# Attention scores in blocks of 32 keys on eight tiles of the TensorE array

**Profiler page.** One profiled execution on the slowest core, in us unless ns is written; L12 is line 12 of the kernel. 1 busy time (PEld: TensorE's weight loads), 2 busy tenths in 40 slices (PEclk: granted clock), 3 DMA queues, 4 the chain that ended last, 5 costly groups with the idle time before them and its releaser, 6 DMA issues.

```text
span 867.2 us, 14939 instructions
## 1 busy us (share of the span) xinstructions
PE 859.4 (99%) x5749; PEld 706.7 (81%) x5749; DVE 573.9 (66%) x933; ACT 336.1 (39%) x572; POOL 226.1 (26%) x252
## 2 busy tenths in 40 slices
PE   9999999999999999999999999999999999999997
PEld 7888888888888888888888888888888888888876
DVE  8898677766776776555355676667775557655545
ACT  6743233333333333333344444436333335333332
POOL 2243335323352333232561410206030006000000
PEclk9999999999999999999999999999999999999999
DMA  9656345534352433310322111100400000200002
GB/s 270 190 150 168 96 127 122 124 84 121 74 130 68 133 104 90 96 50 1 146 73 73 73 37 37 73 0 1 138 9 0 1 1 1 73 1 1 1 0 73
DMA packets 76524, 65.31 MB, mean 75 GB/s; under 512 B 49232, under 2 KB 65456, under 8 KB 76464
## 3 DMA queue, kind: packets, MB, share of 16 engines
q1 hardware_dynamic: 73392, 58.99, 25.1%
q10 hardware_dynamic: 3072, 5.51, 1.7%
HBM read 50.85 MB, written 13.63 MB: 74 GB/s over the span
## 4 chain that ended last, share of the span: by engine, by line
PE 99%; issue 0%; DVE 0%; ACT 0%; POOL 0%; ACTq 0%; POOLq 0%
PE bank L1335 8%; PE bank L1354 8%; PE bank L1358 8%; PE bank L1355 8%; PE bank L1336 7%; PE bank L1337 7%; PE bank L1599 7%; PE bank L1600 7%; PE bank L1598 7%; PE bank L1577 7%; PE bank L1579 7%; PE bank L1578 7%; PE bank L1392 2%; PE bank L1411 2%; PE bank L1422 2%; PE bank L1400 1%
## 5 line engine op out<-in xcount | busy, mean ns | idle before, releaser
L1028 DVE TENSOR_TENSOR g_lo<-g,g_hi 128x512 fp32r<-128x512 f32 x188 | 150.9, 804 | 94.8 <-ACT g_hi L756 94.7
L756 ACT CAST g_hi<-g 128x512 fp32r<-128x512 f32 x188 | 116.8, 621 | 246.4 <-PE bank L1358 112.3
L1023 DVE SCALAR_TENSOR_TENSOR g<-g,bank 128x512 f32<-128x512 f32 x96 | 65.9, 687 | 119.0 <-ACT g L748 118.1
L748 ACT ACTIVATE g<-bank,half 128x512 f32<-128x512 f32 x96 | 66.2, 689 | 137.1 <-PE bank L1337 136.7
L1354 PE MATMUL bank<-g_hi,w_hi 128*128 128x512 f32 x288 | 112.7, 391 | 0.0
L1358 PE MATMUL bank<-g_hi,w_lo 128*128 128x512 f32 x288 | 112.1, 389 | 0.0
L1355 PE MATMUL bank<-g_lo,w_hi 128*128 128x512 f32 x288 | 112.1, 389 | 0.0
L1335 PE MATMUL bank<-x_hi,w_hi 128*128 128x512 f32 (+1 forms) x282 | 111.8, 396 | 0.0
L1336 PE MATMUL bank<-x_lo,w_hi 128*128 128x512 f32 (+1 forms) x282 | 110.0, 390 | 0.0
L1337 PE MATMUL bank<-x_hi,w_lo 128*128 128x512 f32 (+1 forms) x282 | 109.8, 390 | 0.0
L1599 PE MATMUL bank<-g_lo,w_hi 128*128 128x512 f32 x276 | 107.6, 390 | 0.0
(11 more groups left out here) (204 smaller groups left out, 1484.7 us busy)
## 6 DMA issues: line engine op xcount, KB each, us to landing
x<-w SPq DMA_DIRECT2D x15, 768.0 KB, 4.2
unit_in<-rk_fm SPq DMA_DIRECT2D x21, 448.0 KB, 4.7
unit_in<-rkv_tm SPq DMA_DIRECT2D x20, 288.0 KB, 4.8
unit_in<-rkv_tm SPq DMA_DIRECT2D x40, 144.0 KB, 4.7
unit_in<-w_fm SPq DMA_DIRECT2D x22, 226.2 KB, 4.4
x_saved<-x ACTq DMA_DIRECT2D x6, 768.0 KB, 5.9
x<-x_saved SPq DMA_DIRECT2D x6, 768.0 KB, 5.9
passing<-tmp SPq DMA_DIRECT2D x16, 256.0 KB, 2.0
```

Source lines behind the costliest of these rows:

```text
L756: nc.scalar.copy(g_hi[:, p, :], g[:, p, :]).then_inc(ghi_done, 1)
L1028: nc.vector.tensor_tensor(g_lo[:, p, :], g[:, p, :], g_hi[:, p, :].bitcast(f32), ALU.subtract).then_inc(glo_done, 1)
```

**Timings so far.**

- time, median of 3 runs: 869.21 us (868.94 to 869.52)
- the profiled execution's own time: 868.96 us
- its span, first to last instruction: 867.2 us
- TensorE matmul (PE) busy: 859.4 us, 99%
- TensorE weight load (PEld) busy, overlaps PE: 706.7 us, 81%
- VectorE (DVE) busy: 573.9 us, 66%
- ScalarE (ACT) busy: 336.1 us, 39%
- GpSimd (POOL) busy: 226.1 us, 26%
- chain that ended last: PE 99%; the score matmuls (L1392) 2%
- granted TensorE clock, mean: 1.000

**Computes.**

```python
for t in range(S):
    kt, vt, rt, wt = (k[:, :, t], v[:, :, t], r[:, :, t], w[:, :, t])
    cur = np.einsum('bhd,bhe->bhde', u[None] * kt, vt)
    y[:, :, t] = np.einsum('bhd,bhde->bhe', rt, state + cur)
    state = wt[:, :, :, None] * state + np.einsum('bhd,bhe->bhde', kt, vt)
# x: y as (3072, 384)
x = moe(x, w_in, w_out)      # h = x @ w_in;  (h * relu6(h + 3) / 6) @ w_out, d_ff = 2048
x = moe2(x, w_in, w_out)     # h = x @ w_in;  (h * sigmoid(h)) @ w_out
```

**Modification.** The score block is cut into four blocks of 32 keys per head instead of two of 64; each block is multiplied by the queries from its first token on only. With two heads in two row halves this uses eight array tiles of 64 rows and 32 columns. For the turned pairs the four blocks stand in reverse order (`turned_round`) instead of two halves swapped, and the token loads, the mask, the diagonal and the transposed keys follow: five transfers instead of three, four selects per mask instead of two, five selects per diagonal instead of three, and five transposes instead of three.

```diff
+QUARTERS = range(0, C, Q)
+TM_LOADS = 16 * (1 + len(QUARTERS))
...
+        def turned_round(at):
+            return C - Q - at
...
                 sp.dma_start(tm[:, :, 0:DM // 2], tokens[:, :, 0:DM // 2]).then_inc(tm_loaded[m], 16)
-                sp.dma_start(tm[0:ODD, :, DM // 2:], tokens[ODD:C, :, DM // 2:]).then_inc(tm_loaded[m], 16)
-                sp.dma_start(tm[ODD:C, :, DM // 2:], tokens[0:ODD, :, DM // 2:]).then_inc(tm_loaded[m], 16)
+                for to in QUARTERS:
+                    at = turned_round(to)
+                    sp.dma_start(tm[to:to + Q, :, DM // 2:], tokens[at:at + Q, :, DM // 2:]).then_inc(tm_loaded[m], 16)
...
             def own_diagonal(b, a, c):
-                for heads, tokens, base in ((slice(0, 4), slice(0, C), 0), (slice(4, 8), slice(ODD, C), 0), (slice(4, 8), slice(0, ODD), ODD)):
-                    count = tokens.stop - tokens.start
-                    last = nc.gpsimd.affine_select(out=a_sb[:, heads, tokens], in_=own[:, heads].unsqueeze(2).to_broadcast([P, 4, count]),
-                                                   compare_op=ALU.is_equal, fill=0.0, base=base, pattern=[[0, 4], [1, count]],
+                nc.gpsimd.affine_select(out=a_sb[:, 0:4, :], in_=own[:, 0:4].unsqueeze(2).to_broadcast([P, 4, C]),
+                                        compare_op=ALU.is_equal, fill=0.0, base=0, pattern=[[0, 4], [1, C]], channel_multiplier=-1)
+                for at in QUARTERS:
+                    last = nc.gpsimd.affine_select(out=a_sb[:, 4:8, at:at + Q], in_=own[:, 4:8].unsqueeze(2).to_broadcast([P, 4, Q]),
+                                                   compare_op=ALU.is_equal, fill=0.0, base=turned_round(at), pattern=[[0, 4], [1, Q]],
                                                    channel_multiplier=-1)
                 last.then_inc(diag_done, 1)
...
                         nc.vector.transpose(turned[:, 0:2, :], unit_keys[b % 2][:, 0:2, :])
-                        nc.vector.transpose(turned[:, 2:4, 0:ODD], unit_keys[b % 2][:, 2:4, ODD:C])
-                        nc.vector.transpose(turned[:, 2:4, ODD:C], unit_keys[b % 2][:, 2:4, 0:ODD]).then_inc(keys_turned, 1)
+                        for at in QUARTERS:
+                            last = nc.vector.transpose(turned[:, 2:4, at:at + Q], unit_keys[b % 2][:, 2:4, turned_round(at):turned_round(at) + Q])
+                        last.then_inc(keys_turned, 1)
...
-            def scores_by_quarters(rk, banks):
-                early, late, every = slice(0, ODD), slice(ODD, C), slice(0, C)
+            def scores_by_eighths(rk, banks):
                 for i in (0, 2, 1, 3):
-                    for q in range(2):
-                        rows = slice(ODD * q, ODD * q + D)
-                        for to, keys, queries in ((early, early, every), (late, late, late)) if i < 2 else ((early, late, late), (late, early, every)):
-                            last = nc.tensor.matmul(banks[q][to, i * C + queries.start:i * C + queries.stop], rk[rows, 1, i, keys], rk[rows, 0, i, queries],
+                    for at in QUARTERS:
+                        to = at if i < 2 else turned_round(at)
+                        for q in range(2):
+                            rows = slice(ODD * q, ODD * q + D)
+                            last = nc.tensor.matmul(banks[q][to:to + Q, i * C + at:i * C + C], rk[rows, 1, i, at:at + Q], rk[rows, 0, i, at:C],
                                                     start=True, stop=True)
```

More of the change, by code:

```diff
@@ L596, in _ @@
             pool.wait_ge(turned_later, 1)
[L597 to L602, removed]
+            for at in QUARTERS:
+                nc.gpsimd.affine_select(out=later_of[at:at + Q, 1, :], in_=later_of[at:at + Q, 1, :], compare_op=ALU.is_gt, fill=0.0,
+                                        base=-turned_round(at), pattern=[[1, C]], channel_multiplier=-1).then_inc(turned_later, 1)
+            pool.wait_ge(turned_later, 1 + len(QUARTERS))
             def first_products(b):
@@ L623, in own_products @@
                 rk, w, tm = units[m]
-                pool.wait_ge(tm_loaded[m], 48 * taken(b, c))
+                pool.wait_ge(tm_loaded[m], TM_LOADS * taken(b, c))
                 pool.wait_ge(masked, 2 * a)
@@ L828, in attention @@
                     if k == MIDDLE:
-                        middle_kept(b, a, tm[:, 2, :], tm_loaded[b % 2], 48 * taken(b, c))
+                        middle_kept(b, a, tm[:, 2, :], tm_loaded[b % 2], TM_LOADS * taken(b, c))
                     if k == KEEP:
@@ L1131, in attention @@
                         dve.wait_ge(diag_done, a + 1)
-                        dve.wait_ge(turned_later, 3)
-                        dve.wait_ge(scores_full, 2 * B + 4 * (a - B + 1))
+                        dve.wait_ge(turned_later, 1 + len(QUARTERS))
+                        dve.wait_ge(scores_full, 2 * B + 2 * len(QUARTERS) * (a - B + 1))
                         nc.vector.tensor_copy(mask_ready[:, :], half[:, :])
@@ L1435, in attention @@
                     if k == SCORES:
-                        scores_by_quarters(rk, banks)
+                        scores_by_eighths(rk, banks)
                     if k == OUTER:
                         pe.wait_ge(masked, 2 * a + 2)
-                        pe.wait_ge(tm_loaded[b % 2], 48 * taken(b, c))
+                        pe.wait_ge(tm_loaded[b % 2], TM_LOADS * taken(b, c))
                         pe.wait_ge(keys_moved[b % 2], 64 * taken(b, c))
```

**Effect.** Change in run time: +0.24%.

The changed kernel takes 871.12 us (median of 12 runs, 870.28 to 871.97), the kernel before in the same comparison 869.10 us: ratio 1.0024, 95% interval 1.0016 to 1.0032. It is slower by 2.0 us. The forecast was 867.7 us.

A forecast was written before the change was run, and what follows sets the result against it. TensorE, 99% busy, was taken to bound the kernel; each score block would fall from 0.83 to about 0.77 us, 0.06 to 0.1 less, over 20 blocks 1.2 to 2 us, giving 867.7 us, range 866.3 to 875.

The forecast's parts named there:

- work on the other engines has slack: Five selects and five transposes per unit instead of three, five token transfers instead of three: claimed to add no time.
- only the length of the 20 score blocks: TensorE's score matmuls: each block claimed 0.06 to 0.1 us shorter, over 20 blocks 1.2 to 2 us.
- columns set a block's length: Score block on TensorE: columns per tile fall from 384 to 320, 0.645 us to 0.54 us.
- 0.84 ns per column and record: Score matmuls: 277 ns for 128 columns against 223 for 64, so 54 ns per 64 columns; every matmul has two records.
- some 0.19 us of start and drain: Old score block: the rest of its 0.83 us beyond 0.645 us of columns, taken as start, switch and drain.
- the 0.77 forecast: Changed score block: 0.54 us of columns, about 0.04 more for unhidden loads, and start and drain: about 0.77 us.
- the first 0.1 us of a block (8 ns per instruction): Old block's start: four matmuls and eight loads under way in 0.1 us, read as 8 ns per instruction.
- the 26 ns per record later on: Old block's later records: one per 26 ns, a pace claimed to come from the columns.
- strongest way to the other side: Score block: TensorE starts in order, can't feed eight tiles; 885 us at 26 ns, 873 at 8; slower given 0.30.
- the likeliest case: Whole kernel: shorter score blocks make it faster, 867.7 us, chance of faster 0.42.

**Why the prediction was wrong.**

The prediction said: TensorE bounds the kernel here, work on the other engines has slack, and only the length of the 20 score blocks (the score matmuls of one unit, 16 before and 32 after, two records each) counts. This was right. With the score block alone put back to four tiles of 64 columns, and all other edits kept (five token transfers, more selects and transposes), the kernel took 868.97 us against 868.86 us before. And the measured loss, 871.12 - 869.10 = 2.0 us, is that of 20 blocks of 931 ns instead of 831.

It said that columns set a block's length: 0.84 ns per column and record on each tile, plus some 0.19 us of start and drain. As a bound for a block that nothing else holds up this was right too: with half of the changed matmuls, 160 columns per tile, a block took 443 ns; the other half's columns would add 267 ns, 0.71 us in all (an estimate from these two), which is even less than the 0.77 forecast.

The step that failed was that the other 32 records would come at the pace of their columns; for their supply the sum had nothing. That was read from the first 0.1 us of a block (8 ns per instruction) and from the 26 ns per record later on, "but there the columns explain the pace", both in the old block with its 32 records. The main cause of the loss is that **TensorE holds only some 32 matmul records with their loads in the making, and takes in the next ones as the oldest end**. The changed block has 64. In its trace records 1 to 32 start within 277 ns, and then a hole follows: record 33 starts at 320 ns, record 34 at 429, and the first record of the 18th matmul at 437, although its tile had nothing to do from about 0.3 us on. Against an unhindered block of 0.71 us the hole costs 0.22 us, against the old block 0.10.

That a place comes free when the oldest record ends is read from that 18th matmul, since record 34 proves nothing: it is the second record on the tile of record 33, whose 128 columns (107 ns) end at about 429 by themselves. The second record of the block's first matmul ends at 403 ns in the changed order, and the weight load of the 18th matmul starts at 434. With short matmuls first it ends at 246 ns, and the 18th matmul's load starts at 277, although the 17th matmul's second record comes only at 357. Both times the load starts 31 ns behind the old record's end. With a semaphore count (the increment that tells VectorE that scores are done) on every matmul, so also on the first, the two loads start at 460 and 302 ns, some 25 ns later; in the short-first order all starts ahead of the 18th matmul's stay within 1 ns or so. So what holds a place is the whole time from a record's start to its end and its count, 0.19 to 0.29 us for a record whose columns take 0.03 to 0.11 us. The ends are modelled by the profiler; the starts are measured.

Four kinds of evidence hold this up, each with a number:

- Number of records alone, without the new tiles: the kernel before with each 128-query score matmul issued as two of 64, 48 records instead of 32 and the same columns, took 870.86 us against 868.86; its block 954 ns instead of 831, of which the short records themselves explain some 12 (an estimate).
- The edge: exactly 32 records took 443 ns; two matmuls more, on two different tiles, made it 769 ns, where their columns alone would make it 630.
- Order: the same 32 matmuls with short ones first took 762 ns per block (868.2 to 868.5 us), grouped by block 1191 ns (876.21 us), as changed 931 ns. A fixed price per record can't do that. The gain of the short-first order is what the limit asks for. The loss of the order grouped by block is not shown to be: its 17th matmul, on a tile not used before, started at 500 to 505 ns, though the block's first matmul had ended by 403.
- A wrong reading that fell with it: the average of 11.6 ns per record, (0.93 - 0.19) / 64, looks like an issue rate. It is the mean of 7 ns (the first eight records), a hole, and 17 ns per matmul.

The prediction's strongest way to the other side was near the truth in kind and not in size. It had TensorE start in order and unable to keep eight tiles fed, priced as a uniform rate: 885 us at 26 ns per record, 873 us at 8 ns per instruction. The measured 871.12 us lies inside the range given (866.3 to 875), but the likeliest case, 867.7 us and faster, had the wrong sign.

The Trainium skill, page "TensorE: Matmul & The Clock Gate" (the specification table at its head), gives TensorE a queue of 64 with a partial reorder window. By that figure a matmul record and its load take two places, and 32 pairs fill it (an estimate worked out from the page's figure); the traces agree, with the edge between 32 and 36 records and the jump from 277 to 320 ns in the start of records 32 and 33. The page doesn't say when a place comes free; that a record keeps it until it and all older ones have ended is inferred from the starts of the 18th matmul's load in the two orders, with few and with many counts.

What stays open: the exact number of places (a block of 33 or 34 records wasn't tried), what held the 17th matmul in the order grouped by block, and a single wait at the end of the loop over steps, 0.51 us in the changed kernel ("issue": it waited for nothing that the profile shows) and absent in the one before. It came in some kernels with the long program (0.3 us more in one run of the short-first order, none in its repeat). The page of the changed kernel has 53 instruction transfers instead of 40, but so has the repeat without the wait, so fetching instructions alone doesn't explain it; the cause wasn't tested. In the profiled execution of that repeat the shorter blocks came through in full: 15.4 us for the 20 instead of 16.6, span 865.9 instead of 867.2. In the medians of the two runs (868.47 and 868.20 against 868.91 us) 0.4 and 0.7 us of the 1.4 are seen; where the rest goes is not shown.

The wait in the timeline of the changed kernel, at TensorE's first matmul behind the loop:

```profile
269.25 0.49 PE L1341 MATMUL bank<-x_hi,w_hi 128*128 x1 [0.51 <-issue]
```

**What to carry to other kernels.**

Before cutting fp32 matmuls finer, to skip masked work or to fill more tiles of the array, count the records of one burst. Up to 32 (16 fp32 matmuls, two records each) the columns set the pace here. Beyond that the end of the oldest record did, and whether the cut paid hung on the order: 931 ns as changed against 831 before, but 762 with short matmuls first and long ones apart, and 1191 grouped by block. Put semaphore counts on the last matmul of each tile only. Look at the starts of single records or at the loads under way, since a busy share of 99% hides such a hole.

**What the runs showed of the hardware.**

- Behind the 32nd record, a semaphore count on every matmul made them come in 42 ns apart instead of 17, 25 ns more for each count: the changed order with 32 counts in a block instead of 8 took 1232 ns instead of 931, 877.49 us instead of 871.12. Among the first 32 records counts cost nothing; they start by 279 ns with and without. The Trainium skill, page "TensorE: Matmul & The Clock Gate", section "The cost: per-tile semaphore tail", says that counts of tiles are written one after another at 26.3 ns each. The traces agree with the size (25 ns), and show besides that counts cost throughput within the burst and not at its tail alone.
- In the changed kernel, records of different tiles overtake: in the first 46 ns eight records with columns 128, 128, 96, 96, 64, 64, 32, 32 start, one per matmul, ahead of any matmul's second record; behind the 32nd record the first matmul's second record (429 ns) starts before the next matmul's first (437 ns), although that tile was free.
- Whole matmuls overtake as well. In the short-first order the 13th matmul starts at 85 ns and the 9th, whose tile is still busy with the 5th, only at 163.
- A load of 32 weight columns that nothing hides makes the first record on a tile 27 ns longer (293 ns instead of 266 for 128 columns), one of 64 columns 53 ns (320 instead of 267 to 269).
